# A new stage table for a recurrence kernel: the state's sum, decay and scans moved among the inverse's steps, two transposes moved ahead of the last portion

### What does this kernel compute?

```python
for t in range(S):                       # S = 768, D = 40, state is D x D for each head
    y[:, :, t] = einsum('bhd,bhde->bhe', r[t], state)
    Sa = einsum('bhde,bhe->bhd', state, a[t])
    state = state * w[t][:, :, None, :] - einsum('bhd,bhe->bhde', Sa, b[t]) + einsum('bhd,bhe->bhde', v[t], k[t])
x = y.reshape(3072, 320)
h = maximum(maximum(x @ w1, x @ w2), x @ w3)          # 768 columns
x = h @ w_out                                         # 320 columns
h = x @ w_in                                          # 2048 columns
g = h * tanh(softplus(h))                             # Mish
out = g @ w_out2
```

### What does the change do?

The slots of the chain and of the preparations are given by a new table, `SLOT`. A portion (`P`) can stand in any slot, behind the other work of it. The step `s` of VectorE is split into `sum` and `decay`. The scans move from slots 9 to 12 to slots 7 to 13, and they stand behind the slot's portion in the schedule, where they stood ahead of it. VectorE makes the pair mask and `xt_b` ahead of `nf`. The copy of `kt` goes from ScalarE to VectorE. The second `up` matmul group of a unit gets another bank. VectorE's first clearing goes behind its part of the first `n`. The counters start at 0 in place of 1; `ONE` goes out of every wait. Some tiles are written over the 40 used rows alone.

```diff
-        CHAIN = {0: "z", 2: "u", 4: "s", 5: "ru", 6: "y"}
-        NEXT = {8: "s0", 10: "ak", 12: "rv", 13: "bt", 14: "kt"}
-        SCALE = {9: 0, 10: 1, 11: 2, 12: 3}
-        FILLED = (1, 3, 5, 7, 9, 11, 13, 15)
+        SLOT = ("z P", "u", "P", "s", "sum ru", "P", "y", "decay P", "s0", "P", "ak", "P", "rv", "P", "bt kt P", "")
+        CHAIN, NEXT = ("z", "u", "s", "sum", "ru", "y", "decay"), ("s0", "ak", "rv", "bt", "kt")
+        SCALE = {7: 0, 9: 1, 10: 2, 11: 3, 13: 4}
+        FILLED = [i for i, steps in enumerate(SLOT) if "P" in steps.split()]
...
                 for i, (kind, k) in enumerate(PREP):
                     if g + 1 < NS:
                         run(kind, g + 1, k)
-                    if i in CHAIN and not (CHAIN[i] == "s" and last(g)):
-                        run(CHAIN[i], g, 0)
...
-                    if i in NEXT and g + 1 < NS and not (NEXT[i] == "s0" and last(g)):
-                        run(NEXT[i], g + 1, 0)
+                    for step in SLOT[i].split():
+                        if step in CHAIN and not (step in ("s", "sum", "decay") and last(g)):
+                            run(step, g, 0)
...
+                        if step in NEXT and g + 1 < NS and not (step == "s0" and last(g)):
+                            run(step, g + 1, 0)
+                        if step == "P" and u >= 0:
+                            for kind_, m, j in PORTIONS[(g % 2) * len(FILLED) + FILLED.index(i)]:
+                                run(kind_, u + (kind_ == "xs"), (m, j))
                     if i in SCALE and g + 2 < NS:
                         run("scale", g + 2, SCALE[i])
-                    if u >= 0:
-                        for kind_, m, j in PORTIONS[(g % 2) * len(FILLED) + FILLED.index(i)] if i in FILLED else ():
-                            run(kind_, u + (kind_ == "xs"), (m, j))
...
# TensorE
-            for counter in counters:
-                pe.sem_inc(counter, ONE)
...
                 if kind == "up":
                     if m == 0:
                         pe.wait_ge(e2, u * KT + KT)
-                    else:
-                        pe.wait_ge(m_g, ONE + u * M2 + m)
-                    in_halves(bank[P_UP][:, 0:NT], w_hi["w_in2"], w_lo["w_in2"], x2_hi, x2_lo, m).then_inc(p3, 1)
+                    elif m > 1:
+                        pe.wait_ge(m_g, u * M2 + (1 if m == 2 else m))
+                    in_halves(bank[up_bank(m)][:, 0:NT], w_hi["w_in2"], w_lo["w_in2"], x2_hi, x2_lo, m).then_inc(p3, 1)
...
# VectorE
-                if part == 2:
+                if part == 4:
...
                 if kind == "ready":
-                    clear()
-                    dve.wait_ge(s_const, NC_FIRST)
+                    dve.wait_ge(s_const, NC_FIRST)
+                if kind == "seed" and g == 0:
+                    clear()
...
                 if kind == "n":
-                    nc.vector.tensor_tensor(nf[:, :, :], pt(P_T), wide(lower), ALU.mult).then_inc(e_n, 1)
                     nc.vector.tensor_tensor(t_b[:, :, :], pt(P_T), wide(pair), ALU.mult).then_inc(pair_ok, 1)
                     nc.vector.tensor_tensor(xt_b[:, :, :], t_b[:, :, :], wide(eye_b), ALU.add).then_inc(x0_ok, 1)
+                    nc.vector.tensor_tensor(nf[:, :, :], pt(P_T), wide(lower), ALU.mult).then_inc(e_n, 1)
...
-                if kind == "s":
+                if kind == "sum":
...
+                if kind == "decay":
```

More of the change, by code:

```diff
@@ L36 @@
 HALF = [slice(r0, r0 + C) for r0 in HROWS]
+USED = [slice(r0, r0 + D) for r0 in HROWS]
 SCATS = 10
-ONE = 1
 def recurrence_and_experts(nc, a_in, bk, wdec, rv_in, vt_in, w1, w2, w3, wo1, wi2, wo2, out):
@@ L98, in recurrence_and_experts, with up_bank @@
         P_E = (5, 6, 7)
-        P_UP, P_DOWN = 5, (6, 7)
+        P_DOWN = (6, 7)
+        def up_bank(m):
+            return 6 if m == 1 else 5
         def pt(i):
@@ L193, in schedule @@
                 run(kind, 0, k)
-                if i in NEXT and NEXT[i] != "s0":
-                    run(NEXT[i], 0, 0)
+                for step in SLOT[i].split():
+                    if step in NEXT and step != "s0":
+                        run(step, 0, 0)
                 if i in SCALE:
@@ L202, in schedule @@
                         run(kind, g + 1, k)
-                    if i in CHAIN and not (CHAIN[i] == "s" and last(g)):
-                        run(CHAIN[i], g, 0)
-                    if i in CHAIN and CHAIN[i] == "s" and last(g) and g + 1 < NS:
-                        run("wipe", g, 0)
-                    if i in NEXT and g + 1 < NS and not (NEXT[i] == "s0" and last(g)):
-                        run(NEXT[i], g + 1, 0)
+                    if (g, i) == (2, 0):
+                        run("xs", 0, 0)
+                    for step in SLOT[i].split():
+                        if step in CHAIN and not (step in ("s", "sum", "decay") and last(g)):
+                            run(step, g, 0)
+                        if step == "s" and last(g) and g + 1 < NS:
+                            run("wipe", g, 0)
+                        if step in NEXT and g + 1 < NS and not (step == "s0" and last(g)):
[3 more added lines that the diff above has]
+                                run(kind_, u + (kind_ == "xs"), (m, j))
                     if i in SCALE and g + 2 < NS:
                         run("scale", g + 2, SCALE[i])
-                    if u >= 0:
-                        if (g % 2, i, u) == (0, 0, 0):
-                            run("xs", 0, 0)
-                        for kind_, m, j in PORTIONS[(g % 2) * len(FILLED) + FILLED.index(i)] if i in FILLED else ():
-                            run(kind_, u + (kind_ == "xs"), (m, j))
-                    elif 1 <= i <= CUTS:
+                    if u < 0 and 1 <= i <= CUTS:
                         run("cut", 0, g * CUTS + i - 1)
@@ L253, in load_vt @@
                 if g >= 1:
-                    sp.wait_ge(p_z, ONE + g)
-                    sp.wait_ge(p_s, ONE + ends(g))
+                    sp.wait_ge(p_z, g)
+                    sp.wait_ge(p_s, ends(g))
                 for h, rr in enumerate(HALF):
@@ L285, in run @@
                     u = g // 2
[L286 to L289, removed]
+                    sp.wait_ge(e_y, g + 1)
+                    sp.wait_ge(p1, max(u - 1, 0) * 3 * M1)
+                    sp.wait_ge(xh_ok, max(u - 1, 0) * KT)
+                    sp.wait_ge(x_cut, max(u - 1, 0) * KT)
                     ys_b = ys[:, :, :].rearrange("p (b n) c -> p b n c", b=2)
@@ L426, in _, with stacked @@
             STRAIGHT = [(pp, h) for pp in range(NPP) for h in range(2)]
-            def stacked(bk, sums, n, start="each"):
+            def stacked(bk, sums, n, start="each", out=HALF):
                 for pp, h in STRAIGHT:
                     fresh = start == "each" or (start == "first" and pp == 0)
-                    final = nc.tensor.matmul(pt(bk)[HALF[h], pp, 0:n], kb[:, h, pp, :], sums[:, h, pp, 0:n],
+                    m = out[h].stop - out[h].start
+                    final = nc.tensor.matmul(pt(bk)[out[h], pp, 0:n], kb[:, h, pp, 0:m], sums[:, h, pp, 0:n],
                                              start=fresh, stop=True, skip_group_check=start != "each")
@@ L450, in prepare @@
                 if kind == "n":
-                    pe.wait_ge(a_scaled, ONE + g + 1)
-                    pe.wait_ge(scaled, ONE + 2 * g + 1)
-                    pe.wait_ge(e_r, ONE + NN * g)
+                    pe.wait_ge(a_scaled, g + 1)
+                    pe.wait_ge(scaled, 2 * g + 1)
+                    pe.wait_ge(e_r, NN * g)
                     for pp, h in STRAIGHT:
@@ L486, in prepare @@
                 if kind == "rv":
-                    pe.wait_ge(v_landed, ONE + 16 * (g + 1))
-                    pe.wait_ge(r_landed[g % 2], ONE + 16 * (g // 2 + 1))
-                    pe.wait_ge(e_s0, ONE + ends(g))
+                    pe.wait_ge(v_landed, 16 * (g + 1))
+                    pe.wait_ge(r_landed[g % 2], 16 * (g // 2 + 1))
+                    pe.wait_ge(e_s0, ends(g))
                     tiles(P_C, v, r[g % 2]).then_inc(p_rv, 1)
                 if kind == "bt":
-                    pe.wait_ge(e_ak, ONE + g + 1)
+                    pe.wait_ge(e_ak, g + 1)
                     turned(P_D, st[g % 2][:, 0, :, :]).then_inc(p_bt, 1)
                 if kind == "kt":
-                    pe.wait_ge(e_rv, ONE + g + 1)
+                    pe.wait_ge(e_rv, g + 1)
                     turned(P_C, st[g % 2][:, 1, :, :]).then_inc(p_kt, 1)
                 if kind == "s0":
-                    pe.wait_ge(t0_ok, ONE + g)
+                    pe.wait_ge(t0_ok, g)
                     for pp, h in STRAIGHT:
-                        final = nc.tensor.matmul(pt(P_C)[HALF[h], pp, 0:D], tv[HALF[h], h, pp, :], eye[HALF[h], 0:D], start=True, stop=True)
+                        final = nc.tensor.matmul(pt(P_C)[USED[h], pp, 0:D], tv[HALF[h], h, pp, 0:D], eye[HALF[h], 0:D], start=True, stop=True)
                     final.then_inc(p_s0, 1)
@@ L504, in chain @@
```

(92 more changed lines are left out.)

147 lines of the change are left out of this document (72 added, 75 removed).

### What did one profiled run look like?

The page is one execution under the profiler, slowest core; times in us unless marked ns, Lnnn a source line. Parts: engine busy times, 40 slices in busy tenths (PEclk is TensorE's granted clock), DMA queues, the critical chain, the costliest instruction groups (busy, mean ns, idle before and its releaser), DMA issues.

```text
span 1318.1 us, 47002 instructions
## 1 busy us (share of the span) xinstructions
PE 1233.2 (94%) x21600; PEld 1073.2 (81%) x21600; DVE 507.5 (39%) x869; ACT 439.9 (33%) x1032; POOL 135.1 (10%) x145
## 2 busy tenths in 40 slices
PE   3768999999999999999999999999999999999998
PEld 3667888988978988887888888897898888888787
DVE  4655423523523433433343342352352343432010
ACT  2553333323333333332333323423323333333211
POOL 5452100001000100000010000000100010000000
PEclk9879999999999999999999999999999999999999
DMA  7245111112110211220211211211111021100000
GB/s 233 57 128 178 51 30 52 41 38 63 42 36 28 62 44 31 58 62 19 59 55 25 60 34 41 61 41 36 51 39 53 23 61 49 34 23 6 6 11 11
DMA packets 73876, 66.90 MB, mean 51 GB/s; under 512 B 47888, under 2 KB 56848, under 8 KB 73296
## 3 DMA queue, kind: packets, MB, share of 16 engines
q1 hardware_dynamic: 73680, 63.89, 16.8%
HBM read 56.00 MB, written 3.93 MB: 45 GB/s over the span
## 4 chain that ended last, share of the span: by engine, by line
PE 90%; DVE 6%; ACT 2%; issue 1%; POOL 1%; DMA 0%; SPq 0%; ACTq 0%; DVEq 0%; POOLq 0%
PE bank L536 26%; PE bank L416 19%; PE bank L581 16%; PE bank L556 8%; PE bank L565 7%; PE bank L432 4%; PE bank L439 3%; PE bank L455 2%; PE bank L484 2%; PE bank L500 2%; DVE t_b L742 1%; DVE nf L731 1%; PE bank L445 1%; DVE t_b L732 1%; DVE xt_b L734 1%
## 5 line engine op out<-in xcount | busy, mean ns | idle before, releaser
L581 PE MATMUL bank<-w_out,gt 128*128 128x320 f32 x768 | 233.9, 432 | 0.0
L739 DVE TENSOR_TENSOR t_b<-bank,level 128x512 bf16<-128x512 f32 x120 | 82.3, 686 | 264.2 <-PE bank L416 264.2
L581 PEld LDWEIGHTS bank<-w_out,gt 128*128 128x128 f32 x768 | 133.2, 189 | 34.4
L536 PE MATMUL bank<-x_hi,w_in_hi 128*128 128x256 f32 x576 | 127.9, 330 | 12.8 <-ACT gt L671 11.9
L671 ACT ACTIVATE gt<-bank 128x256 f32<-128x256 f32 x192 | 73.7, 384 | 197.6 <-PE bank L536 197.3
L795 DVE TENSOR_TENSOR h_t<-bank,h_t 128x256 f32<-128x256 f32 x144 | 61.1, 424 | 181.3 <-PE bank L536 180.7
L603 ACT ACTIVATE x_b<-bank 128x512 bf16<-128x512 f32 x120 | 71.0, 592 | 175.8 <-PE bank L416 175.8
L536 PEld LDWEIGHTS bank<-x_hi,w_in_hi 128*128 128x128 f32 x576 | 85.4, 188 | 36.1 <-ACT gt L671 21.4
L556 PE MATMUL bank<-x_t,w_exp 128*128 128x256 f32 x432 | 112.0, 395 | 0.9 <-ACT gt L603 0.9
L565 PE MATMUL bank<-h_t,w_mid 128*128 128x256 f32 x432 | 98.2, 382 | 0.7 <-DVE h_t L795 0.7
L536 PE MATMUL bank<-x_hi,w_in_lo 128*128 128x256 f32 x576 | 98.8, 279 | 0.0
(11 more groups left out here) (109 smaller groups left out, 1981.0 us busy)
## 6 DMA issues: line engine op xcount, KB each, us to landing
st<-bk SPq DMA_DIRECT2D x24, 512.0 KB, 3.9
dec<-wdec SPq DMA_DIRECT2D x24, 260.0 KB, 2.9
ak<-a_in SPq DMA_DIRECT2D x48, 128.0 KB, 3.9
v<-rv_in SPq DMA_DIRECT2D x24, 256.0 KB, 2.7
r<-rv_in SPq DMA_DIRECT2D x24, 256.0 KB, 2.8
tv<-vt_in SPq DMA_DIRECT2D x48, 80.0 KB, 2.6
vu<-vt_in SPq DMA_DIRECT2D x48, 80.0 KB, 2.7
out<-gt SPq DMA_DIRECT2D x24, 160.0 KB, 1.9
```

The source lines that it names most:

```text
L536: final = nc.tensor.matmul(o, w[:, k, m * PB:(m + 1) * PB], x[:, k, :], start=(i == 0), stop=(i == len(parts) - 1))
L581: final = nc.tensor.matmul(bank[P_DOWN[t]][:, 0:DM], gt[:, at:at + PB], w_out2[:, m, :], start=(m == 0), stop=(m == M2 - 1))
L739: nc.vector.tensor_tensor(t_b[:, :, :], pt(P_T), wide(level_mask[x]), ALU.mult).then_inc(e_t, 1)
```

### How fast was the old version?

| quantity | value |
|---|---|
| median of three runs | 1318.13 us |
| profiled execution: its own time, its span | 1319.83 us, 1318.1 us |
| TensorE matmul busy | 1233.2 us (94%) |
| VectorE busy | 507.5 us (39%) |
| ScalarE busy | 439.9 us (33%) |
| GpSimd busy | 135.1 us (10%) |
| chain that ended last, by engine | PE 90%, DVE 6%, ACT 2% |
| TensorE busy in 0 to 133 us | 87.65 us |
| TensorE busy in 200 to 1200 us | 971.03 us |
| granted TensorE clock, mean | 0.991 |

### What was predicted before the run?

TensorE was taken to bound the kernel, busy 971 of 1000 us, so only its waits could be won: 1318.1 - 39 saved + 28.5 added = 1307.6 us. Predicted 1308 us, range 1296 to 1316.

### Faster or slower?

The kernel now needs 2.3% less time.

| | before | after |
|---|---|---|
| median | 1318.2 us (1317.3 to 1318.81) | 1288.03 us (1286.18 to 1288.31) |
| ratio, 95% interval | | 0.9769 [0.9752, 0.9786] |
| profiled execution, its span | 1319.83, 1318.1 us | 1286.18, 1284.5 us |
| TensorE busy | 1233.2 us | 1204.7 us |
| span less TensorE busy | 84.9 us | 79.8 us |

The kernel is 30.2 us faster; 10.5 were forecast (1318.1 to 1307.6 by the sum), and 1288 lies 8 us under the range. The last two lines of the table are the surprise: TensorE's idle time fell by 5 us only, while its 21600 matmuls, as many as before, took 28.5 us less of its time. The two profiled executions differ by 33.6 us of span, more than the medians, as the one of the changed kernel was the fastest of its four (granted clock 0.996, the others 0.993 and 0.994).

A forecast was written before the change was run, and what follows sets the result against it.

The forecast's parts named there:

- only its waits can be won, and no matmul goes away: TensorE, busy 971 of the 1000 us from 200 to 1200: a gain can come only from its waits.
- the waits of the last inverse steps: TensorE's waits for VectorE behind the scans, up to 4.4 us in opening steps: spreading scans removes 11 of 14.3 us.
- The scans behind an `h` portion: Slots 7 and 9, ten even steps: scans delay the masked copy, 1.35 and about 1.5 us idle, 28.5 us added.
- The portion between `n` and `seed`: At each step's start, a portion between these two covers TensorE's wait for `xt_b`: 16 us saved.
- The second bank: Experts' second `up` in another bank: a unit's two waits for Mish go, 12 us saved.
- The opening: Kernel start: first `n` ahead of the clearing, 3 us earlier than at 13.1; clearing before the first masked copy costs 1.
- the last cut weights: Experts that come sooner will wait for these weights, some 2 us.
- The slower rival: Scans behind portions meet GpSimd, 2.05 us each: ten steps pay 44.5 us; with 28 us won, 1335 us; slower: chance 0.07.

### Why was the prediction wrong in size and right in direction?

The kernel came out 30.2 us faster, 1318.2 to 1288.0, where 10.5 were forecast. Every term of the forecast is a saving or a loss of TensorE's waiting, and for the long stretch the waits nearly cancelled, as forecast. The error is in what it left out: TensorE's busy time.

Some words for what follows. A step of the recurrence holds 16 slots for the inverse. It begins with `n` and `seed`; `seed` needs `xt_b`, which VectorE makes from `n`. Then `t` and `g` alternate: TensorE can begin `g` only when VectorE has made its masked copy of `t`, some 1.2 us after `t` began, and what stands between the two is covered by that time. A portion is a piece of the experts' dense matmuls. Beside the inverse, `z` and `u` are matmuls on the way to the state, `s` updates it, and `s0` transposes it. Mish is the experts' activation on ScalarE.

**The step that failed: "only its waits can be won, and no matmul goes away".** The number of matmuls stayed at 21600, but their busy time fell from 1233.2 to 1204.7 us, while TensorE's idle time fell from 84.9 to 79.8. So the main cause of the measured outcome is that TensorE's matmuls take less time: 28.5 of the 33.6 us between the two profiled executions, some of it by the clock in the opening. In the 18 steps from 3 to 20, at full granted clock in both kernels, the busy time fell 18.7 us and the idle time rose by 1. The waits won there (for `xt_b` and for Mish, 28 us from 150 us on) and the waits added (the scans, forecast at 28.5) came out near zero. Three things make up the 18.7 us.

- *Narrow weights.* The 1408 matmuls of `s` and `s0` have 40 weight columns in place of 64, as they write the 40 used rows alone. The forecast had no term for it; the moving operand kept its 40 columns. The two groups fell from 24.9 and 24.3 us busy to 17.9 and 17.3. With the 64 columns put back the kernel took 5.8 us more by the ratios (8.9 by the spans, part of it a lower clock in the opening). In the 18 steps that variant was 9.9 us busier and 5.8 us longer: `s` stands behind a `g`, where its saving of 0.32 us a step counts, and `s0` stands between a `t` and its `g`, where the saving is waited out. With nothing but the narrow weights the old kernel, in which both stand between a `t` and its `g`, gained 5.4 us.
- *The last portion behind the transposes.* Four transposes cost 0.65 us ahead of small bf16 matmuls and 0.41 to 0.49 ahead of a portion, and 0.2 us of waiting goes too. With the old placing the kernel took 8.7 us more. The forecast put the waits of the last inverse steps down to the spread scans, and it had nothing for the transposes.
- *The rest.* Taken from start to start, the first two make up 8.6 and 4.0 of the 18.7 us. The other 6 are the net of small differences at the borders between groups (0.04 to 0.1 us each). Half of them lie beside the first portion: the matmuls of `z` take 1.06 us and not 1.13, the second half of `seed` 0.25 and not 0.35, 3 us in 18 steps. With that portion moved back behind `seed`, the busy time of the 18 steps rose by 9.5 us, and both savings were gone. What makes such a border cost more or less stays open, and the other 3 us weren't taken apart.

**The scans behind an `h` portion: right in mechanism and sum.** The forecast was 1.35 us of waiting behind the first scan and 1.5 behind the second, in ten even steps, 28.5 us. The trace has 1.48 and 1.32 in all ten, 28 us; the two parts miss by as much in opposite directions. The first wait is longer since `s0` covers less of it: with its 64 columns put back it was 1.16. The second is shorter than the first, though a reciprocal stands ahead of its scan, as the group between `t` and `g` is a longer one there. With the decay and the scans moved ahead of the portion the kernel took 1260.81 us, 28 less by the ratios and 25 by the spans. This is the loss that the change carries.

**The portion between `n` and `seed`, 16 us: right in size, only in part for its reason.** The 15.7 us of waits for `xt_b` are gone. But most of that comes from VectorE making `xt_b` ahead of `nf`: with the portion moved back, 3.9 us of it returned. The kernel still lost 29 us, 18.5 of them to a wait of `u` for ScalarE's `zt`, which comes later because `nf` does; the forecast did not see it, because the portion in place hides it.

**The second bank, 12 us: right against the kernel before.** The waits for Mish fell from 11.9 to 1.4 us. Taken back alone, the bank costs 22 us, since ScalarE, which works in order, has its copies of `n` and `z` ahead of Mish in the new place.

**The opening: right at its start, and otherwise partly luck.** The first `n` started at 9.67 us in place of 13.10, as forecast, VectorE's clearing then held the first masked copy (a wait of 2.5 us where it was 0.85), and the waits of the last inverse steps fell from 14.3 to 2.5 us in the whole span, where 11 were forecast. At the `n` with which the 18 steps begin the kernel led by 8.2 us. The forecast's terms for the opening come to about 4: 11 us for the first `n`, the last inverse steps and the cut weights, less the 4 us of last inverse steps that the trace has in the long stretch (20 waits of 0.2 us), less 2.85 for the scans of step 2. But TensorE's idle time fell by 1.7 us only: the masked copies of the two steps without portions made it wait 4.2 us where it had not waited before, and the experts' first `h` waited 2.5 us for the low part of `x`, where the forecast had 2 for the last cut weights. The other 6.5 us of the lead are busy time: 2792 matmuls took 107.3 us at a mean granted clock of 0.97, against 113.7 at 0.93. The forecast had no term for the clock, and other orders of the changed kernel had means from 0.92 to 0.98 there, so no run shows that this part comes from the new order.

**The end** gave 7.6 us, 3.2 of them in TensorE's busy time. The other 4.4 are waits that the trace names: those over 0.1 us came to 7.4 us before and 2.9 after. Two for `xt_b` (1.6 us), six for Mish (2.8) and two for the last copy (0.4) are gone, and 0.4 us for the masked copy have come.

The slower rival, scans at 2.05 us each, did not come: the two scans take 1.24 us in every step with portions. The range failed because it was drawn around the sum of the waits alone.

### What carries over to other kernels?

Where TensorE is 97% busy, read the diff for the shape of every matmul, the weights' columns too, and for what stands next to what, before summing the waits: here the waits of the long stretch cancelled, and shapes and neighbours made the gain. Price an instruction in an in-order engine by what must follow it there: 1.24 us of scan ahead of the maxima was free, and behind them it cost 1.3 to 1.5 us a time. Parts of a table change don't add up: the waits that the second bank takes away were 12 us in the old order, and taking it back in the new one cost 22; the narrow weights pay in full only where no copy is being waited for. And where the granted clock differs between executions, as in the opening here, look at it before a lead is put down to the order.

### What did the runs show of the hardware?

- The time of a small f32 matmul went with its weights' columns. With 40 moving columns in both, 32 matmuls of `s` followed each other at 33 ns with 64 weight columns (1.06 us) and at 23 ns with 40 (0.74 us), and the mean duration of their weight loads (LDWEIGHTS) fell from 138 to 122 ns. The Trainium skill, "TensorE: Matmul & The Clock Gate", section "LDWEIGHTS (loading the stationary operand)", says that a load's time goes with its columns and not with its rows; for the columns this case agrees, by 10 ns from matmul to matmul and 16 ns for a load. By the page's formula, columns divided by 1.2 in ns, one load would be estimated to shorten by 20 ns; what was measured is less.
- The same four transposes take 0.65 us from start to next start ahead of small bf16 matmuls and 0.41 to 0.49 ahead of 128-wide f32 ones.
- The same work in the opening took the more busy time the lower the mean granted clock was: the changed kernel's 2792 matmuls were busy 107.3 us at 0.97, and 112.4 us at 0.92 with its first portion back behind `seed`. Of the opening's steps only one has portions, so the two orders differ little there. These are means over stretches at either of two levels, 1.2 and 2.4 GHz.
